# Attention value sums kept with features on partitions, added by ScalarE and VectorE and scaled by GpSimd

### Which function is being tuned?

```python
# attention, for each head
scores = scale * np.matmul(q, k.transpose(0, 1, 3, 2))
scores = np.where(mask, scores, -1000000000.0)      # mask: equal hash buckets
scores = scores - np.max(scores, axis=-1, keepdims=True)
attn = np.exp(scores)
attn = attn / (np.sum(attn, axis=-1, keepdims=True) + 1e-09)
out = np.matmul(attn, v)
# heads side by side: x is (1536 tokens, 512)
x = out.transpose(0, 2, 1, 3).reshape(B * S, H * D)
h = x @ w_in                                        # FFN, 512 -> 2048 -> 512
r = np.maximum(h, 0.0)
x2 = (s * (r * r) + b) @ w_out
# then 8 experts, one for each token, on x2
```

### Which lines change?

The 64 rows of remainder sums are copied by ScalarE from the upper PSUM partitions to partitions 0 to 63 (o_lo), and VectorE adds the 64 lower rows from PSUM, so x_pair keeps features on partitions. The inverse row sums, one for each token and with tokens on partitions, are stored to DRAM, loaded back broadcast over 64 partitions (inv_across), and GpSimd multiplies x_pair by them. The fold products and the FFN's turns of x are gone; the FFN's x is rounded and split straight from x_raw in SBUF. x_pair has two buffers.

```diff
@@ -482,9 +484,23 @@
                 sp.dma_start(kq_lo[D:P, j, :].bitcast(f32), kq_hi[0:D, j, :].bitcast(f32)).then_inc(bits_placed[j], 16)
 
             def store_pair(i):
-                sp.wait_ge(result_done, 4 * i + 4)
-                sp.dma_start(x_pairs[i, :, :], x_pair[:, :, :].rearrange("p t d -> p (t d)"))\
+                sp.wait_ge(scaled, 2 * i + 2)
+                sp.dma_start(x_pairs[i, :, :], x_pair[i % 2][:, :])\
                     .then_inc(pairs_stored, 16)
+
+            def store_inverse(h):
+
+                sp.wait_ge(norm_step, 2 * h + 2)
+                sp.dma_start(inv_rows[h, :].rearrange("(p t) -> p t", t=NT), inv_sum[:, h % 2, :]).then_inc(inv_stored, 16)
+
+            def spread_inverse(h):
+
+                at = h % 2 * D
+                if h >= 2:
+                    sp.wait_ge(scaled, h - 1)
+                sp.wait_ge(inv_stored, 16 * h + 16)
+                sp.dma_start(inv_across[at:at + D, :], inv_rows[h:h + 1, :].to_broadcast([D, S]))\
+                    .then_inc(inv_spread[h % 2], 16)
 
             def load_x(c):
                 for kd in range(KD):
...
@@ -521,19 +537,25 @@
                     load_qk(h + 3)
                 if h + 1 < NH:
                     place_bits(h + 1)
+                if h >= 1:
+                    store_inverse(h - 1)
                 if h + 1 < NH:
                     load_w_in(h + 1)
                 load_w_out(h)
                 if h + 2 < NH:
                     sp.wait_ge(v_ready, h + 1)
                     load_v(h + 2)
-                if h >= 2 and h % 2 == 0:
-                    store_pair(h // 2 - 1)
+                if h >= 1:
+                    spread_inverse(h - 1)
+                if h >= 3 and h % 2 == 1:
+                    store_pair((h - 3) // 2)
                 if h == NH - 2:
                     for j in range(2):
                         sp.wait_ge(qk_split[j], NH // 2)
                     sp.wait_ge(pairs_stored, 16 * PPB)
                     load_x(0)
+            store_inverse(NH - 1)
+            spread_inverse(NH - 1)
             store_pair(PAIRS - 1)
 
             def load_early():
...
@@ -643,6 +665,15 @@
                 pool.wait_ge(v_rounded, h + 1)
                 nc.gpsimd.tensor_tensor(v_split[:, j, :, D:P], v_nat[:, j, :, :],
                                         v_split[:, j, :, 0:D].bitcast(f32), ALU.subtract).then_inc(v_ready, 1)
+
+            def scale(h):
+
+                at = h % 2 * D
+                pool.wait_ge(inv_spread[h % 2], 16 * (h // 2) + 16)
+                pool.wait_ge(result_done, 2 * h + 2)
+                rows = x_pair[h // 2 % 2][at:at + D, :].rearrange("d (t p) -> d t p", p=P)
+                inv = inv_across[at:at + D, :].rearrange("d (p t) -> d t p", t=NT)
+                nc.gpsimd.tensor_tensor(rows, rows, inv, ALU.mult).then_inc(scaled, 1)
 
             def share_of_w_in(n):
                 pool.wait_ge(w_in_loaded[n % 2], 16 * (n // 2) + 16)
...
@@ -693,8 +718,18 @@
             for h in range(1, NH):
                 if h + 1 < NH:
                     qk(h + 1)
+                    pool.wait_ge(qk_split[(h + 1) % 2], (h + 1) // 2 + 1)
+                else:
+                    pool.wait_ge(v_ready, h)
+                if h >= 2:
+                    scale(h - 2)
+                    pool.wait_ge(scaled, h - 1)
                 share_of_w_in(h)
                 v_parts(h)
+            pool.wait_ge(v_ready, NH)
+            scale(NH - 2)
+            pool.wait_ge(scaled, NH - 1)
+            scale(NH - 1)
             pool.wait_ge(w_step, 2 * NH)
             pool.sem_inc(w_in_split, 1)
 
...
@@ -844,28 +879,27 @@
 
             def invert_sums(h):
                 dve.wait_ge(exp_done, NT * h + NT)
+                if h >= 2:
+
+                    dve.wait_ge(inv_stored, 16 * h - 16)
                 nc.vector.tensor_scalar(sum_eps[:, :], row_sum[:, h % 2, :], 1e-9, None, ALU.add).then_inc(norm_step, 1)
                 dve.wait_ge(norm_step, 2 * h + 1)
-                nc.vector.reciprocal(inv_sum[:, :], sum_eps[:, :]).then_inc(norm_step, 1)
+                nc.vector.reciprocal(inv_sum[:, h % 2, :], sum_eps[:, :]).then_inc(norm_step, 1)
 
             def result(h, c):
 
-                if c == 0:
-                    dve.wait_ge(norm_step, 2 * h + 2)
-                    if h % 2 == 0 and h >= 2:
-
-                        dve.wait_ge(pairs_stored, 16 * (h // 2))
-                dve.wait_ge(folded, 2 * h + c + 1)
-                nc.vector.tensor_tensor(x_pair[:, c * HT:(c + 1) * HT, h % 2 * D:(h % 2 + 1) * D],
-                                        ps[:, 7, 0:HALF].rearrange("p (t d) -> p t d", d=P)[:, :, 0:D],
-                                        inv_sum[:, c * HT:(c + 1) * HT].unsqueeze(2).to_broadcast([P, HT, D]),
-                                        ALU.mult).then_inc(result_done, 1)
+                at = h % 2 * D
+                if c == 0 and h % 2 == 0 and h >= 4:
+
+                    dve.wait_ge(pairs_stored, 16 * (h // 2 - 1))
+                dve.wait_ge(o_saved, 2 * h + c + 1)
+                nc.vector.tensor_tensor(x_pair[h // 2 % 2][at:at + D, c * HALF:(c + 1) * HALF], ps[0:D, 6, 0:HALF],
+                                        o_lo[0:D, c, :], ALU.add).then_inc(result_done, 1)
 
             def x_split(c, kd):
                 m = KD * c + kd
-                bank = kd if c == 0 else 2
                 dve.wait_ge(x_hi_done, m + 1)
-                nc.vector.tensor_tensor(x_parts[:, c % 2, 1, kd, :], ps[:, bank, :],
+                nc.vector.tensor_tensor(x_parts[:, c % 2, 1, kd, :], x_raw[:, kd, :, :].rearrange("p t c -> p (t c)"),
                                         x_parts[:, c % 2, 0, kd, :].bitcast(f32), ALU.subtract).then_inc(x_lo_done, 1)
 
             first_head_bits()
...
@@ -874,6 +908,10 @@
             for h in range(NH):
                 for t in range(NT):
                     g = NT * h + t
+                    if t == 0 and h >= 1:
+                        result(h - 1, 0)
+                    if t == 3 and h >= 1:
+                        result(h - 1, 1)
                     if g + 2 < NT * NH:
                         row_maximum(g + 2)
                     probs_lo(g)
...
@@ -884,14 +922,10 @@
                         invert_sums(h - 1)
                     if t == 0 and h + 1 < NH:
                         bits(h + 1)
-                    if t == 2 and h >= 1:
-                        result(h - 1, 0)
-                    if t == 4 and h >= 1:
-                        result(h - 1, 1)
+            invert_sums(NH - 1)
+            result(NH - 1, 0)
             x_split(0, 2)
             x_split(0, 3)
-            invert_sums(NH - 1)
-            result(NH - 1, 0)
             result(NH - 1, 1)
             dve.wait_ge(small_loaded, 64)
 
...
@@ -1245,8 +1279,8 @@
                 act.wait_ge(pv_done, hh + 1)
                 if hh >= 2:
 
-                    act.wait_ge(folded, hh - 1)
-                nc.scalar.activation(o_sb[:, c, :], ps[:, 6, 0:HALF], ACT.Copy).then_inc(o_saved, 1)
+                    act.wait_ge(result_done, hh - 1)
+                nc.scalar.activation(o_lo[0:D, c, :], ps[D:P, 6, 0:HALF], ACT.Copy).then_inc(o_saved, 1)
 
             def exponentials(g):
                 m, h, t = g % 2, g // NT, g % NT
...
@@ -1273,9 +1307,10 @@
 
             def x_round(c, kd):
                 m = KD * c + kd
-                bank = kd if c == 0 else 2
-                act.wait_ge(x_ready, m + 1)
-                nc.scalar.activation(x_parts[:, c % 2, 0, kd, :], ps[:, bank, :], ACT.Copy).then_inc(x_hi_done, 1)
+                if kd == 0:
+                    act.wait_ge(x_loaded, 16 * x_loads(c))
+                nc.scalar.activation(x_parts[:, c % 2, 0, kd, :], x_raw[:, kd, :, :].rearrange("p t c -> p (t c)"),
+                                     ACT.Copy).then_inc(x_hi_done, 1)
 
             act.wait_ge(qk_loaded[0], 32)
             for c in range(2):
...
@@ -1294,14 +1329,15 @@
             for h in range(NH):
                 for t in range(NT):
                     g = NT * h + t
-                    if g + 1 < NT * NH:
-                        exponentials(g + 1)
                     if t == 0 and h >= 1:
                         save_half(2 * h - 2)
                     if t == 3 and h >= 1:
                         save_half(2 * h - 1)
+                    if g + 1 < NT * NH:
+                        exponentials(g + 1)
                     probs_hi(g)
                     if g == NT * NH - 2:
+                        act.wait_ge(scores_ready, NT * NH)
                         x_round(0, 0)
                         x_round(0, 1)
             save_half(2 * NH - 2)
...
@@ -1507,9 +1543,9 @@
                     pe.wait_ge(first_hi_done, 2)
                 else:
                     pe.wait_ge(qk_split[j], h // 2 + 1)
-                if h >= 3:
-
-                    pe.wait_ge(result_done, 2 * h - 4)
+                if h >= 1:
+
```

(73 more changed lines are left out.)

### What does the profiler show before the change?

How to read it: one execution, slowest core, us unless ns; L and a number is a source line. 1 busy time by engine, 2 the same in 40 slices (tenths; PEclk the granted TensorE clock), 3 DMA queues, 4 the chain that set the end, 5 groups by cost and what they waited for, 6 DMA issues and landing times.

```text
span 741.9 us, 11794 instructions
## 1 busy us (share of the span) xinstructions
PE 721.9 (97%) x3922; PEld 621.6 (84%) x3923; DVE 459.3 (62%) x1021; ACT 341.0 (46%) x665; POOL 129.8 (17%) x161
## 2 busy tenths in 40 slices
PE   7899999999999989999999999999999999999995
PEld 6799999999999878888888888888888888888884
DVE  7999999999999854444543434347757722222271
ACT  5887878878788733333312222222465211111150
POOL 4344333443333100000000000000001121211111
PEclk9999999999999999999999999999999999999998
DMA  7455454554544220000300001005062610101010
GB/s 175 117 152 150 133 137 133 155 146 133 141 111 123 97 79 1 1 0 1 114 0 1 1 0 57 1 1 224 18 250 79 254 58 29 58 29 57 29 58 4
DMA packets 36641, 61.37 MB, mean 83 GB/s; under 512 B 6031, under 2 KB 18015, under 8 KB 36576
## 3 DMA queue, kind: packets, MB, share of 16 engines
q1 hardware_dynamic: 33936, 52.80, 24.4%
q0 software_dynamic: 2400, 7.34, 3.0%
q10 hardware_dynamic: 240, 0.39, 0.2%
HBM read 38.18 MB, written 9.96 MB: 65 GB/s over the span
## 4 chain that ended last, share of the span: by engine, by line
PE 91%; DVE 4%; ACT 1%; DMA 1%; SPq 1%; issue 1%; ACTq 0%; POOL 0%; DVEq 0%; POOLq 0%
PE ps L1499 55%; PE ps L1554 9%; PE ps L1569 8%; PE ps L1541 4%; PE ps L1542 4%; PE ps L1583 3%; PE ps L1519 2%; PE ps L1786 2%; PE ps L1703 1%; DVE neg_max L825 1%; PE ps L1757 1%; DVE pt_lo L840 1%; PE ps L1689 1%; DMA kq_lo<-kq_hi 1%; PE ps L1725 1%
## 5 line engine op out<-in xcount | busy, mean ns | idle before, releaser
L1499 PE MATMUL ps<-x_parts,w_in_hi 128*128 128x512 f32 x384 | 118.4, 389 | 0.0
L902 DVE TENSOR_TENSOR g_sb<-g_sb 128x512 f32<-128x512 f32 x48 | 33.2, 692 | 124.3 <-ACT g_sb L1318 124.3
L1254 ACT ACTIVATE probs<-ps,row_bias,row_scale 128x768 f32<-128x768 f32 x96 | 95.3, 993 | 20.4 <-DVE row_bias L831 20.3
L1266 ACT ACTIVATE pt_hi<-ps 128x384 fp32r<-128x384 f32 x192 | 84.4, 491 | 30.4 <-PE ps L1554 28.7
L840 DVE TENSOR_TENSOR pt_lo<-ps,pt_hi 128x384 fp32r<-128x384 f32 x192 | 97.1, 547 | 0.8 <-ACT pt_hi L1266 0.8
L825 DVE TENSOR_REDUCE neg_max<-ps 128x1 f32<-128x768 f32 x96 | 91.5, 953 | 8.3 <-PE ps L1542 7.9
L1318 ACT ACTIVATE g_sb<-ps 128x512 f32<-128x512 f32 x48 | 28.7, 598 | 142.6 <-PE ps L1499 142.6
L1554 PE MATMUL ps<-ident,probs 128*128 128x128 f32 x576 | 83.2, 279 | 2.7 <-DVE pt_lo L840 2.7
L1499 PEld LDWEIGHTS ps<-x_parts,w_in_hi 128*128 128x128 f32 x384 | 72.0, 188 | 14.9
L1554 PEld LDWEIGHTS ps<-ident,probs 128*128 128x128 f32 x576 | 64.3, 140 | 21.2 <-issue 15.1
L1499 PE MATMUL ps<-w_out_hi,g_hi 128*128 128x512 f32 x192 | 77.1, 402 | 1.5 <-DVE g_lo L910 1.5
(11 more groups left out here) (222 smaller groups left out, 1240.6 us busy)
## 6 DMA issues: line engine op xcount, KB each, us to landing
w_in_raw<-in_moe_w_in SPq DMA_DIRECT2D x16, 256.0 KB, 3.1
w_out_raw<-in_moe_w_out SPq DMA_DIRECT2D x16, 256.0 KB, 3.2
early_w<-in_moe_w SPq DMA_DIRECT2D x8, 512.0 KB, 7.3
second_w<-in_moe_w SPq DMA_DIRECT2D x8, 512.0 KB, 6.1
w_raw<-in_moe_w SPq DMA_DIRECT2D x4, 1024.0 KB, 8.5
kq_raw<-in_q SPq DMA_DIRECT2D x16, 192.0 KB, 3.9
v_nat<-in_v SPq DMA_DIRECT2D x16, 192.0 KB, 3.4
x_pairs<-x_pair SPq DMA_DIRECT2D x8, 384.0 KB, 2.4
```

Of the source, the lines that this page charges most:

```text
L902: nc.vector.tensor_tensor(g_sb[:, m, :], g_sb[:, m, :], g_sb[:, m, :], ALU.mult).then_inc(g_step, 1)
L1254: nc.scalar.activation(probs[:, m, :].rearrange("p (c n) -> p c n", c=2), banks(2 * m, 2), ACT.Exp, bias=row_bias[:, m:m + 1], scale=row_s ...
L1266: nc.scalar.activation(pt_hi[:, c, a * HT:(a + 1) * HT, x * P:(x + 1) * P], ps[:, 4 + a, 0:HALF].rearrange("p (k n) -> p k n", n=P), ACT.C ...
L1499: ins = nc.tensor.matmul(out, stationary[a], moving[b], start=first and (a, b) == passes[0], stop=last and (a, b) == passes[-1])
```

### What were the times without the change?

| what | value |
|---|---|
| time, median of 3 runs | 744.13 us (743.86 to 745.26) |
| profiled execution, its own time | 743.64 us |
| span of the profile | 741.9 us |
| granted PE clock, mean | 0.992 |
| busy in the span: PE / DVE / ACT / POOL | 721.9 / 459.3 / 341.0 / 129.8 us |
| the chain that ended last: PE / DVE | 91% / 4% |
| storing a pair (x_pairs from x_pair), issue to landing | 2.4 us |

### What did the forecast say?

The matmul engine was taken to bound steady attention, only just, with the bound moving to VectorE. From 744.1 us, 0 for attention, +0.8 before the FFN and -3.6 in it gave 741.3 us, range 737.5 to 745.5.

### Did it help?

Run time stayed within half a per cent, up by 0.47%.

The changed kernel takes 747.67 us (median of 5 runs, 747.38 to 748.72) against 744.52 us (743.86 to 745.26) in the same runs: ratio 1.0047, 95% interval 1.0036 to 1.0058. It is slower: by 3.2 us between the medians, by 3.5 us by the ratio, which takes in all runs. Its profiled execution took 748.37 us, with a span of 746.5 us, 4.6 us longer than before.

What follows compares the result with a forecast made beforehand.

Steps and rivals of the forecast that it cites:

- The bound moves to VectorE, and a head stays about as long, 0 us.: Steady attention: matmul engine falls to near 14.2 us a head, VectorE needs about 15.5; 0 us, give or take 3, over 15 heads.
- GpSimd, 6 of 15.5 us busy, has room for a scaling of about 1.8 us.: Attention heads: GpSimd can take on the scaling, sized by its 768-column subtraction.
- The signal to the FFN waits for two transfers of somewhat over 2 us each and a scaling of 1.8, and folds and turns leave the path: 0 to 2 us later, +0.8.: Between attention and FFN: some 2 us of folds and turns go, but the FFN's start signal stands behind GpSimd's last scaling.
- The FFN loses its turns, -3.6 us.: In the matmul-bound FFN: the 32 turns of chunks two and three go, at 0.45 us for four.
- The strongest way to the slower side: VectorE waits at each result for ScalarE's copy, 6 us, 747 us.: Attention: VectorE, without slack, waits 0.2 us twice a head; about 747 us; slower by over 0.2% had chance 0.17.

### Why was the prediction wrong?

The forecast was 741.3 us, in a range of 737.5 to 745.5, and faster; the kernel became slower, 747.67 against 744.52 us.

**The main cause.** VectorE's add of 1e-9 to a head's six row sums is held when it begins while GpSimd is at work. The change put GpSimd to work just then, and VectorE had just become the bound. In the changed kernel 12 of the 16 adds are held, before none, and the 16 together grew from 2.6 us to 10.1 us. With a reduction in the place of the add (it copies the six sums and leaves the 1e-9 out) the kernel took 739.72 us, 0.58% under the kernel before, where the change alone is 0.47% over it; with GpSimd's scaling merely moved behind its other work it took 741.37 us. So 7.5 us are lost to this one instruction.

The Trainium skill has the rule, in "SBUF — State Buffer", section "Who interferes with whom": VectorE and GpSimd share a pair of SBUF ports as an exclusive lock, and a VectorE tensor_scalar in a two-port mode that comes second blocks until GpSimd's instruction ends, while a tensor_reduce does not contend on trn2. The traces agree on both: the add ended 0.03 us behind GpSimd's instructions that ended at 129.47 and at 161.44 us, and a reduction took 0.15 us in the middle of one. The Trainium skill's page "VectorE: DVE Perf Modes", section "What auto-detection actually checks", ties the mode to a single source and a destination in SBUF with outermost dimensions both even or equal; that fits six elements. No run here tried this add with another count, but the kernel has an instruction of the same form on one element, the row scale made from the row maximum: it took 0.15 to 0.16 us in all 96 tiles, 36 of them begun while GpSimd was at work. So not every VectorE instruction of this form is held, and what decides it is not shown here.

**Step by step.**

- *The bound moves to VectorE, and a head stays about as long, 0 us.* The mechanism was right and the size too, but for the held add. From a head whose add is not held to the next the changed kernel takes 15.42 us, before 15.54 in the mean, and with the reduction the heads follow each other at 15.41. The prediction called the wait for scores VectorE's only real one; its own rows also show 2.8 us over 28 results waiting for the folds, 0.2 us a head, a reading that cost little. VectorE's result took 546 ns, forecast 547. The step that failed is the sum of VectorE's head: it counted two longer results and took every other VectorE instruction at its old duration, the add at 0.16 us where it measured 0.63 in the mean. It gave the meeting with GpSimd no price at all.
- *GpSimd, 6 of 15.5 us busy, has room for a scaling of about 1.8 us.* The scaling took 2.26 us, and GpSimd has room for that by its busy share; no other engine waited for GpSimd within the heads. But the scaling waits for the inverses to land, and GpSimd's shares of w_in and v, which stand behind it, moved with it to the moment of the add. In the kernel before GpSimd waited for scores at that time. This is where the argument broke: slack on an engine says nothing about when it works, and against whom.
- *The signal to the FFN waits for two transfers of somewhat over 2 us each and a scaling of 1.8, and folds and turns leave the path: 0 to 2 us later, +0.8.* The sum was near, partly by luck. The transfers took 1.4 and 3.6 us, and the scaling wasn't on the path: the FFN's first matmul began 0.35 us after the scaling's start. From the 15th of the 16 adds to that matmul 17.35 us passed, before 17.6. What the term put at nothing is the matmul engine's clock: idle for 2.5 us before the FFN, the engine ran its first 12 matmuls in 4.64 us, before 2.78, with a granted clock of 0.57 over 4 us. That is 1.9 us, the second loss. With the signal given before the last scalings the FFN started 2.4 us sooner, its first 12 matmuls took 3.73 us, and the kernel took 743.39 us, 0.51% or 3.8 us under the change as it stands.
- *The FFN loses its turns, -3.6 us.* Right. From the first to the last matmul on w_in_hi it took 274.8 us before and 272.6 after, and 1.9 us of the latter are the slow start. With the scaling moved back on GpSimd the FFN started at 267.8 us with its clock up, and the same stretch took 271.0 us, 3.8 less than before; there the low clock fell on the value sums ahead of it.
- *The strongest way to the slower side: VectorE waits at each result for ScalarE's copy, 6 us, 747 us.* It hit the time by luck and missed the cause. Within the heads there was no such wait; the last result of all waited 1.7 us.

Added up by the two profiles: the first add 1.1 us later, 7.5 for the held adds, -1.7 for 14 heads that are shorter otherwise, -0.2 to the FFN's first matmul, 1.9 for the clock and -4.1 for the turns make 4.5 of the 4.6 us.

With both costs taken out (the reduction, without the 1e-9, and the early signal) the kernel took 736.83 us, 0.96% under the kernel before: the idea behind the change is worth about 7 us, and 10.6 us were lost to a meeting of two engines and to the place of one signal.

**What stays open.** The first add of the changed kernel begins 1.1 us later than before; 0.55 us of that is the first result, now ahead of it, and the rest was not followed. In this profile the matmul engine ran at a lower clock from 15 to 20 us (0.67), but with the reduction the first add came just as late, at 32.51 us, with the clock up (1.00). What brings the clock down at the start of the FFN is not isolated either: it fell in the changed kernel and in all four variants of it, each with a gap of 1.9 us in the matmul engine's work ahead, whether or not the 2.5 us followed.

### What carries over to other kernels?

When work moves to an engine with slack, ask at which moment of the cycle it will run and which instructions of the bounding engine it will meet there, not only how much of it fits; a tiny instruction of 0.16 us that grows to 1 us doesn't show on a page of the costliest groups, so compare mean durations of the same instruction in two traces. When VectorE sets the pace beside a busy GpSimd, look at each of its small SBUF-to-SBUF operations for this: a held one is worth putting in a form that isn't held, or GpSimd's order worth shifting away from it. And a signal that releases the next stage belongs behind the work it speaks of alone, not behind the waits of whatever the engine does last.

### What did the runs show of the hardware?

A VectorE add of six elements from SBUF to SBUF took up to 1.08 us beside GpSimd work and 0.16 us without, while the same six elements by a reduction took 0.15 us in the middle of a GpSimd subtraction of 1.30 us. The reciprocals of the same six sums kept to 0.19 us in all kernels, and an instruction of the add's form on one element to 0.15 to 0.16 us. Of 16 adds the 12 that began while GpSimd was at work were held until it was done; one that began 0.03 us ahead of GpSimd took 0.16 us.

The matmul engine's clock fell to its lower level, 1.2 GHz, around the start of the FFN: in the changed kernel after 1.9 and then 2.5 us of idleness within 7 us (granted clock 0.57 over 4 us, the first 12 matmuls 4.64 us), and with the signal given early after the 1.9 us alone (0.62 over 4 us, 3.73 us). With the scaling moved last it fell right behind the 1.9 us, in the last value sums (0.57 over 4 us, 3.90 us for 12 matmuls, before 2.32), and the FFN after 1.6 us more of idleness ran at 2.4 GHz (1.00). In the kernel before, whose gaps up to there are 0.7 us or less, it stayed at 2.4 GHz (1.00, 2.78 us).
